# Weight combinations placed before the softplus operations in VectorE's program

## The edit

VectorE's `combine` of a block f moves from behind the softplus (and `normalise`) to ahead of it, behind the split of g, the turn, the split of x and the shift. ScalarE's, TensorE's and the DMA queue's programs are unchanged.

```diff
@@ VectorE, tile(t, ...), for f in range(FB) @@
                     if scored_next:
                         shift(*scored_next, att_ps, probs[:], True, True)
-
-
+                    at = combo_at(t, f)
+                    if at:
+                        combine(*at)
                     dve.wait_ge(plus_one, n + 1)
                     nc.vector.scalar_tensor_tensor(out=expo[:, b], in0=gsum[:, b], scalar=1.0,
...
                     if scored_next:
                         normalise(*scored_next, probs[:])
-                    at = combo_at(t, f)
-                    if at:
-                        combine(*at)
```

## The computation

```python
# attention in chunks of 64 over q, k, v of shape (8, 8, 576, 64)
attn = softmax(scale * q_c @ k_c.T)
x = (attn @ v_c)            # -> 4608 tokens x 512
# first MLP, 512 -> 2048 -> 512
h = x @ w_in
g = np.maximum(h, 0.0) + np.log1p(np.exp(-np.abs(h)))
y = g @ w_out
# second MLP, 512 -> 768 -> 512
h = np.maximum(np.maximum(y @ w1, y @ w2), y @ w3)
out = h @ w_out2
```

## Baseline

| what | value |
|---|---|
| time, median of three | 1579.67 us |
| profiled execution, its own time / span | 1575.3 us / 1573.5 us |
| mean granted TensorE clock | 0.963 |
| TensorE (PE) busy | 1435.5 us, 91% |
| VectorE (DVE) busy | 974.4 us, 62% |
| ScalarE (ACT) busy | 724.8 us, 46% |
| chain that ended last: DMA w_scratch<-combo | 7% of the span |
| ScalarE's copies of y (L659), start: tile 0 / 6 / 7 | 135.9 / 842.3 / 934.2 us |
| VectorE's softplus operations, L936 and L876 (same shape) | 702 and 714 ns each |
| w_scratch<-combo, x63, 256 KB, issue to landing | 2.0 us |

### Its profile

One profiled execution on the slowest core, in us unless ns is written; L12 is line 12 of the kernel. 1 busy time (PEld: TensorE's weight loads), 2 busy tenths in 40 slices (PEclk: granted clock), 3 DMA queues, 4 the chain that ended last, 5 costly groups with the idle time before them and its releaser, 6 DMA issues.

```text
span 1573.5 us, 25550 instructions
## 1 busy us (share of the span) xinstructions
PE 1435.5 (91%) x9826; PEld 1240.3 (79%) x9826; DVE 974.4 (62%) x1759; ACT 724.8 (46%) x1394; POOL 85.0 (5%) x82
## 2 busy tenths in 40 slices
PE   5999789789789879789879999999999999999999
PEld 4778667668567668667668888799999999999998
DVE  6887667667657667667667755564544635645543
ACT  4545445445445445445445555533433433333332
POOL 6640000000000000000000000020000000000000
PEclk9999989989989989989989999999999999999999
DMA  6312121121122112121112013474554544644532
GB/s 234 116 65 69 56 80 61 63 81 64 42 76 73 61 67 75 55 80 61 61 67 68 8 58 110 147 255 141 161 172 134 164 157 139 188 141 155 181 108 94
DMA packets 89689, 164.72 MB, mean 105 GB/s; under 512 B 9952, under 2 KB 9952, under 8 KB 89568
## 3 DMA queue, kind: packets, MB, share of 16 engines
q1 hardware_dynamic: 89568, 163.09, 31.3%
HBM read 127.66 MB, written 35.39 MB: 104 GB/s over the span
## 4 chain that ended last, share of the span: by engine, by line
PE 59%; DVE 19%; DMA 8%; ACT 7%; issue 6%; SPq 0%; ACTq 0%; DVEq 0%
PE pair L432 11%; PE pair L433 11%; PE pair L434 11%; PE pair L561 8%; PE pair L559 8%; PE pair L562 8%; DMA w_scratch<-combo 7%; DVE probs_t L864 4%; DVE gsum L941 4%; DVE expo L936 4%; ACT g_hi L654 2%; DVE g_lo L876 2%; ACT gsum L693 1%; ACT expo L688 1%; DVE combo L895 1%
## 5 line engine op out<-in xcount | busy, mean ns | idle before, releaser
L432 PE MATMUL pair<-x_hi,win_hi 128*128 128x512 f32 x576 | 240.8, 418 | 8.6 <-DVE gsum L944 8.6
L432 PE MATMUL pair<-g_hi,wout_hi 128*128 128x512 f32 x576 | 225.9, 392 | 13.2 <-DVE g_lo L876 13.2
L433 PE MATMUL pair<-x_hi,win_lo 128*128 128x512 f32 x576 | 233.9, 406 | 0.0
L434 PE MATMUL pair<-x_lo,win_hi 128*128 128x512 f32 x576 | 232.4, 403 | 0.0
L433 PE MATMUL pair<-g_hi,wout_lo 128*128 128x512 f32 x576 | 224.3, 389 | 0.0
L434 PE MATMUL pair<-g_lo,wout_hi 128*128 128x512 f32 x576 | 224.2, 389 | 0.0
L876 DVE TENSOR_TENSOR g_lo<-gsum,g_hi 128x512 fp32r<-128x512 f32 x144 | 102.8, 714 | 192.0 <-ACT g_hi L654 192.0
L654 ACT CAST g_hi<-gsum 128x512 fp32r<-128x512 f32 x144 | 89.1, 619 | 146.1 <-DVE gsum L944 140.4
L936 DVE SCALAR_TENSOR_TENSOR expo<-gsum,expo 128x512 f32<-128x512 f32 x144 | 101.0, 702 | 82.5 <-ACT gsum L693 80.8
L432 PEld LDWEIGHTS pair<-x_hi,win_hi 128*128 128x128 f32 x576 | 114.9, 200 | 40.3 <-DVE gsum L944 13.7
L432 PEld LDWEIGHTS pair<-g_hi,wout_hi 128*128 128x128 f32 x576 | 108.1, 188 | 41.9 <-DVE g_lo L876 19.6
(11 more groups left out here) (106 smaller groups left out, 2774.8 us busy)
## 6 DMA issues: line engine op xcount, KB each, us to landing
slot<-w_scratch SPq DMA_DIRECT2D x252, 256.0 KB, 3.4
w_scratch<-combo SPq DMA_DIRECT2D x63, 256.0 KB, 2.0
q_sb<-q_dram SPq DMA_DIRECT2D x36, 256.0 KB, 2.9
k_sb<-k_dram SPq DMA_DIRECT2D x36, 256.0 KB, 3.3
v_sb<-v_dram SPq DMA_DIRECT2D x36, 256.0 KB, 3.5
y_scratch<-stage SPq DMA_DIRECT2D x36, 256.0 KB, 2.2
y_raw<-y_scratch SPq DMA_DIRECT2D x36, 256.0 KB, 4.0
out_dram<-stage SPq DMA_DIRECT2D x36, 256.0 KB, 2.0
```

Of the source, the lines that this page charges most:

```text
L432: pe.matmul(ps, w_hi, x_hi_, start=start, stop=False)
L433: pe.matmul(ps, w_lo, x_hi_, start=False, stop=False)
L434: return pe.matmul(ps, w_hi, x_lo_, start=False, stop=stop)
```

## Forecast, written ahead of the run

The prediction took tiles 1 to 6 to be bound by a chain through the weight combination, not TensorE; going from 117.7 to 98.7 us per tile saves 6 x 19 = 114 us of 1579.7, giving 1466 us, range 1452 to 1492.

## On the chip

Run time went down by 7.9%.

The kernel after the change takes 1455.06 us (median of four, 1451.68 to 1461.62) against 1580.41 us before in the same comparison: a ratio of 0.9211, with a 95% interval of 0.9175 to 0.9247, or 125 us less. The profiled execution has a span of 1449.9 us, where it was 1573.5 us, and a mean granted TensorE clock of 0.995, where it was 0.963.

The account below looks back on a forecast made before the run.

Parts of the forecast that it names:

- TensorE's work per tile: Tiles 1 to 6: TensorE's matmuls at full clock, 16 x 5.44 + 4 x 2.25 = 96 us per tile.
- the gaps: Some TensorE gaps stay at attention after the change; 98.7 us per tile taken against 96 us of work.
- The chain through the store: First MLP, tiles 1 to 6: ScalarE awaits the combination's store, holding round_g about 2.5 us in some 60 steps.
- The forecast's 114 us: Total saving over six tiles, 6 x 19 us, from 117.7 us per tile before to 98.7 after.
- Rest's end to ScalarE's rounding: The store takes 2.1 us, flying beside three softplus operations of 2.15 us; perhaps 0.3 us of delay stays.
- In exchange 0.45 to 0.95 us stands ahead of g: VectorE's rest, or rest and sum, now precedes g in 63 steps, about 0.7 us on average.
- VectorE, forecast to come out nearly level with TensorE: Four f's: VectorE 22.1 us plus about 2.2 for three combinations and some store waits, against TensorE's 24.1 us.
- The granted clock of 0.92 in the stretch read: Tile 6's stretch: granted clock 0.92, TensorE 89.8 us busy of 108.5; tile 7: 1.00, 96.0 of 96.0.
- The way to the slower side: If 0.7 us ahead of g lay on the chain in all 63 steps with nothing regained: about 1624 us; slower 0.03.

## Looking back

### Why the prediction was right

The forecast was 1466 us, with a range of 1452 to 1492; measured were 1455.06 us. The mechanism and the direction hold. One term of the sum, TensorE's work per tile, was too large, another, the gaps, too small, and it is luck that the two offset each other in part.

**The main cause.** ScalarE takes its program in order, and in it the rounding of the next weight sum stands ahead of the rounding of g. Before the change, that rounding of the sum waited for the store of the sum before it, whose last part (the rest, what the rounding of a sum leaves) VectorE made only after g was complete. g's rounding was held 2.83 us on average in each of 60 blocks, counted from g's end on VectorE; after the change, with the store started ahead of the three softplus operations, 0.29 us. VectorE's split of g and, behind it in program order, its split of x wait for the rounding, and TensorE's attention burst (L474) waits for that split of x: these waits fell from 89.4 to 16.9 us in the six tiles that have combinations. The 60 x 2.54 = 152 us of shorter holding became 127 us of time there. With ScalarE's rounding of the sum moved one block later, and VectorE's program as before the change, the hold was 0.04 us and the kernel took 1431.85 us: the whole gain and 23 us more, without the change. That shows the cause.

**The chain through the store holds g's rounding about 2.5 us in some 60 steps.** Right, and a little low (2.83). The store's landing is the larger part of it, not the whole. With nobody waiting for the landing, in the old order, the kernel took 1473.62 us, 106 us less, and g was still held 1.06 us by VectorE's rest and sum and by the rounding of the sum. With the new order on top of that the kernel took 1440.83 us, 33 us less again. The prediction told the flight as the cause; the 2.5 us that it read, from g's end to g's rounding, had the rest and the rounding of the sum in them as well. The forecast's 114 us were not worked out from this hold but from whole tiles (117.7 us each before, 98.7 taken for after).

**Rest's end to ScalarE's rounding is 2.1 us, about what the three softplus operations take, so 0.3 us of delay stays.** Right: 2.08 us median in both kernels, and 0.29 us stay on average. Where this cover is thinner, the time comes back: with the combination two VectorE operations later the kernel took 1535.4 us, and with a flight lengthened to 3.5 us it took 1547.2 us. The Trainium skill, "DMA: Bandwidth & Descriptors", section "Rules for kernel authors", advises issuing a DMA early, computing, and waiting on its semaphore late. The trace agrees: the flight is 2.0 us from issue to landing in both kernels, and what has changed is that it now runs beside VectorE's softplus.

**In exchange 0.45 to 0.95 us stands ahead of g.** It does, and it costs little. The best measure is a pair of kernels in which g's rounding is held only 0.04 us: 94.7 us per tile with the combination ahead of the softplus and nobody waiting for the landing, 93.0 us with it behind the softplus and ScalarE's rounding of the sum one block later, 1.7 us x 6 = 10 us. The two differ in ScalarE's order too, so the 10 us are not purely VectorE's.

**Full-clock TensorE work is 16 x 5.44 + 4 x 2.25 = 96 us, and 98.7 us per tile is taken.** This is the mis-sized term. After the change the six tiles took 96.6 us each, and with ScalarE's rounding moved 93.0, under the supposed floor. TensorE's work at full clock is 554.4/6 = 92.4 us. The 5.44 us for a block's 24 matmuls were right (0.227 us from start to start). The 2.25 us are the attention burst, 32 matmuls on v and 32 on the scores, charged as 1.13 + 1.10 us: durations that TensorE shows behind a stall of the kernel before, at a granted clock of 0.50. The two parts overlap, so even there the burst takes 1.92 us to the next matmul, and at a granted clock of 1.00 it takes 1.09 us. It is the clock that sets this, not the stall: in the kernel after, two bursts stand behind a gap of 2.34 us each, and one took 1.09 us, the other 1.92. The timeline of the first, of the second, and of one in tile 7 without a gap (start, duration):

```profile
455.52 0.69 PE L474 MATMUL pair<-probs_t,v_sb 64*64 64x64 f32 x32 [2.34 <-DVE x_lo L869]
456.00 0.68 PE L446 MATMUL pair<-k_sb,q_sb 64*64 64x64 f32 x32
648.38 1.13 PE L474 MATMUL pair<-probs_t,v_sb 64*64 64x64 f32 x32 [2.34 <-DVE x_lo L869]
649.27 1.10 PE L446 MATMUL pair<-k_sb,q_sb 64*64 64x64 f32 x32
766.34 0.69 PE L474 MATMUL pair<-probs_t,v_sb 64*64 64x64 f32 x32
766.86 0.65 PE L446 MATMUL pair<-k_sb,q_sb 64*64 64x64 f32 x32
```

and their windows, with the granted clock third from the end:

```profile
455.52:456.61 1.09, 1.09 (x64) 1.02 (x65) 0.87 (x2) 0.98 (x2) 0.00 (x0) 1.00 0.03 13
648.38:650.30 1.92, 1.92 (x64) 1.80 (x65) 1.65 (x4) 0.98 (x2) 0.00 (x0) 0.50 0.46 147
766.34:767.43 1.09, 1.09 (x65) 1.02 (x64) 1.01 (x3) 0.00 (x0) 0.00 (x0) 1.00 0.00 0
```

The floor was thus 3.6 us per tile too high. The gaps were sized the other way: 2.7 us above the floor were forecast, and 96.6 - 92.4 = 4.2 us were measured. The two together make 2.1 us per tile, 13 us over six tiles, about the 11 us by which the forecast was high. Tile 7 had the right floor in it: it lasts 91.9 us from ScalarE's copy of y at the end of tile 6 to the one at its own end, but the window that was read (96.0 us) had 4 us of tile 6 in it, and its full busy share hid that. Four blocks of tile 7 with their burst were put at 24.1 us on TensorE; they take 23.1 (bursts start at 743.3 and 766.3 us). VectorE, forecast to come out nearly level with TensorE, is no limit there: with ScalarE's rounding moved, tiles with combinations run at 93.0 us each.

**The granted clock of 0.92 in the stretch read.** The fall of the clock is part of the price of the stalls. In the kernel before, all 18 attention bursts that follow a stall of 4.2 to 5.8 us in tiles 1 to 6 ran at 0.50; in the kernel after, one burst did. Here are the burst behind 4.7 us without a matmul, TensorE's next stretch and the one behind that, in the kernel before:

```profile
318.05:319.97 1.92, 1.92 (x65) 1.80 (x65) 1.46 (x3) 0.98 (x2) 0.00 (x0) 0.50 0.00 0
319.97:322.69 2.72, 2.72 (x10) 2.15 (x7) 1.37 (x3) 0.00 (x0) 0.00 (x0) 0.50 0.37 117
323.00:329.00 6.00, 6.00 (x28) 4.96 (x27) 4.59 (x7) 4.87 (x9) 0.00 (x0) 1.00 0.32 116
```

0.50 is the 1.2 GHz level and 1.00 the 2.4 GHz one; the same matmul of 512 columns takes 0.63 us in the first and 0.39 us in the second. The Trainium skill, "TensorE: Matmul & The Clock Gate", section "What's actually happening", gives these two levels; these stretches agree. Over tiles 1 to 6 the kernel before stood at 0.92 and the kernel after at 1.00, and that goes with the 40 us by which the same 3840 matmuls got shorter. The prediction had this part in its sum because it compared whole tiles at either clock.

**The way to the slower side** (1624 us, with the combination ahead of g on the chain and nothing given back) did not come about: g's rounding was no longer held, and the combination ahead of g cost at most some 10 us.

### What to carry to other kernels

When an engine waits for a DMA, ask what stands behind that wait in its own program, and measure how long the next thing that others need is held, not how long the wait is: after the change ScalarE still waited 144 us in all for the store, and it cost about 14. There are two cures, starting the store earlier on the producer or moving the waiting instruction behind the urgent one on the waiting engine; here the second, one line in ScalarE's program, gave 148 us where the first gave 125. No kernel with both cures was measured. And a floor for an engine is best taken from a whole period of an undisturbed stretch, from one marker to the next; a duration of TensorE is to be read together with the granted clock at that place.

### What had not been expected of the hardware

The fall of the granted clock hits small matmuls nearly as hard as large ones: a burst of 32 + 32 matmuls of 64 columns took 1.09 us at a granted clock of 1.00 and 1.92 us at 0.50, and the large ones of 512 columns started 0.227 and 0.427 us apart. Behind a gap of the same length, 2.34 us, the clock stood at 1.00 once and at 0.50 another time in one run.

Three stores of 256 KB each, issued one behind the other, landed 3.5 us after their data were ready, where one alone landed in 2.1 us: each further store cost about 0.7 us, not another flight.
